# Readout ahead of the state's update in a chunked retention layer with two dense layers behind it

## The edit

In each chunk the calls of `read_out` and `renew` on TensorE change places. Decayed k of a chunk waits on GpSimd for the update of two chunks before, and so do the loads of k and v; before, y of that chunk, made behind its update, was enough for both.

```diff
             def load_kv(g):
                 if g >= EARLY + 1:
                     sp.wait_ge(y_done, g - 2 + 1)
+                    sp.wait_ge(update_done, updates(g - 2))
...
             def decay_k(g):
                 if g % NC < NC - 1:
                     pool.wait_ge(*landed(g, 2))
+                    if g >= 2:
+                        pool.wait_ge(update_done, updates(g - 2))
...
                 if g > 1:
                     score(g)
                 read_state(g)
+                read_out(g)
                 renew(g)
-                read_out(g)
...
                     if layer == 0 and g < CHUNKS:
                         read_state(g)
+                        read_out(g)
                         renew(g)
-                        read_out(g)
                     to_model(layer, 0, f)
```

## What the kernel has to compute

```
state = gamma * state + k_t (outer) v_t          # per head, gamma = 1 - 2**(-5-h)
y_t   = scale * q_t @ state                      # B=2, H=8, S=768, D=64
x     = y as [1536 tokens, 512]
x     = softplus(x @ w_in) @ w_out               # 512 -> 2048 -> 512
out   = (h * clip(h + 3, 0, 6) / 6) @ w_out2,  h = x @ w_in2
```

## Where the time went without the edit

| what | value |
|---|---|
| time, median of 3 | 556.06 us (555.72 to 557.18) |
| the profiled execution's time, and its span | 557.2 us, 555.4 us |
| TensorE matmul busy | 547.7 us, 99% of the span |
| VectorE busy | 393.5 us, 71% |
| ScalarE busy | 276.4 us, 50% |
| GpSimd busy | 180.2 us, 32% |
| TensorE's share of the chain that ended last | 97% |

### Profiler output for the unedited kernel

How to read it: one execution, slowest core, us unless ns; L and a number is a source line. 1 busy time by engine, 2 the same in 40 slices (tenths; PEclk the granted TensorE clock), 3 DMA queues, 4 the chain that set the end, 5 groups by cost and what they waited for, 6 DMA issues and landing times.

```text
span 555.4 us, 7888 instructions
## 1 busy us (share of the span) xinstructions
PE 547.7 (99%) x2944; PEld 450.9 (81%) x2944; DVE 393.5 (71%) x604; ACT 276.4 (50%) x455; POOL 180.2 (32%) x208
## 2 busy tenths in 40 slices
PE   7999999999999999999999999999999999999997
PEld 6777777888888888888888888888888888888886
DVE  2666576788887777777657576778778888877653
ACT  1564454776878777767213432544444434334211
POOL 2722310007666665510000000007667776610000
PEclk8999999999999999999999999999999999999999
DMA  8666542232221122222233323232224112221522
GB/s 303 266 222 196 189 138 73 77 114 73 80 76 60 56 74 77 77 77 56 96 113 114 114 77 113 77 114 70 82 77 147 52 68 77 76 78 46 182 76 77
DMA packets 24902, 58.46 MB, mean 105 GB/s; under 512 B 2080, under 2 KB 2080, under 8 KB 24864
## 3 DMA queue, kind: packets, MB, share of 16 engines
q1 hardware_dynamic: 24864, 57.95, 32.0%
HBM read 54.79 MB, written 3.15 MB: 104 GB/s over the span
## 4 chain that ended last, share of the span: by engine, by line
PE 97%; DMA 1%; DVE 0%; issue 0%; SPq 0%; ACT 0%; DVEq 0%
PE psum L955 31%; PE psum L956 30%; PE psum L957 30%; PE psum L896 2%; PE psum L949 2%; DMA qk_lead<-qk_in 1%; PE psum L936 1%; PE psum L916 1%; PE psum L1018 1%; SPq L341 0%; DVE probs_lead L681 0%; DVE w_in L656 0%; DVE x_lo L705 0%; ACT g_c L589 0%; DVEq L679 0%
## 5 line engine op out<-in xcount | busy, mean ns | idle before, releaser
L955 PE MATMUL psum<-g_hi,w_out 128*128 128x512 f32 x384 | 150.2, 391 | 0.0
L956 PE MATMUL psum<-g_lo,w_out 128*128 128x512 f32 x384 | 149.5, 389 | 0.0
L957 PE MATMUL psum<-g_hi,w_out 128*128 128x512 f32 x384 | 149.4, 389 | 0.0
L788 DVE TENSOR_TENSOR sums_h<-psum,sums_h 128x512 f32<-128x512 f32 x96 | 64.5, 686 | 44.4 <-PE psum L957 44.4
L453 POOL TENSOR_TENSOR sums<-stage 128x256 f32<-128x256 f32 x16 | 15.4, 960 | 240.7 <-DMA stage<-weights_in 240.7
L955 PE MATMUL psum<-form_hi,w_in 128*128 128x512 f32 x224 | 87.1, 389 | 0.0
L956 PE MATMUL psum<-form_lo,w_in 128*128 128x512 f32 x224 | 87.1, 389 | 0.0
L957 PE MATMUL psum<-form_hi,w_in 128*128 128x512 f32 x224 | 87.1, 389 | 0.0
L955 PEld LDWEIGHTS psum<-g_hi,w_out 128*128 128x128 f32 x384 | 72.1, 188 | 16.0 <-issue 1.2
L957 PEld LDWEIGHTS psum<-g_hi,w_out 128*128 128x128 f32 x384 | 72.1, 188 | 14.9
L956 PEld LDWEIGHTS psum<-g_lo,w_out 128*128 128x128 f32 x384 | 72.1, 188 | 14.7
(11 more groups left out here) (99 smaller groups left out, 783.6 us busy)
## 6 DMA issues: line engine op xcount, KB each, us to landing
stage<-weights_in SPq DMA_DIRECT2D x80, 512.0 KB, 3.8
qk<-qk_in SPq DMA_DIRECT2D x16, 256.0 KB, 3.6
kv<-kv_in SPq DMA_DIRECT2D x6, 512.0 KB, 4.0
qk_lead<-qk_in SPq DMA_DIRECT2D x8, 256.0 KB, 6.8
kv_lead<-kv_in SPq DMA_DIRECT2D x4, 512.0 KB, 8.4
out_t<-raw_b SPq DMA_DIRECT2D x8, 256.0 KB, 4.6
out_t<-g_c SPq DMA_DIRECT2D x4, 256.0 KB, 2.1
table<-table_in SPq DMA_DIRECT2D x1, 518.0 KB, 6.4
```

Source lines behind the costliest of these rows:

```text
L788: dve.tensor_tensor(to, a, b, op).then_inc(combined, 1)
L955: pe.matmul(to, w[0], x[0], start=start, stop=False)
L956: pe.matmul(to, w[0], x[1], start=False, stop=False)
L957: return pe.matmul(to, w[1], x[0], start=False, stop=stop)
```

## Timing with the edit

The kernel needs nearly the same time, 0.20% more.

With the change the kernel takes 557.36 us (median of 20 runs), and the kernel before 555.96 us (20 runs beside them). The ratio is 1.0020, with a 95% interval of 1.0012 to 1.0028: slower by 0.7 to 1.6 us.

The account below looks back on a forecast made before the run. TensorE, busy 99% of the span, was taken to set the time. The swap's direct sum is zero; two lead delays of about 0.44 us add about 0.9, giving 557.0 us, range 555.9 to 558.4.

Parts of the forecast that it names:

- two delays of 0.44 us each: Lead chunks 2, 3 and 4 each make the next scores about 0.44 us late; two delays reach the first hidden product, about +0.9 us.
- The size of one delay: In chunk 2 the readout waits for both mask halves, ends near 19.75, update near 20.27; next scores about 0.44 us late.
- The third delay: Last of the lead delays (chunks 2 to 4): falls largely under the 0.63 us the first hidden product already waits for a weight split.
- No loss in chunks 5 to 11: From chunk 5 on, a hidden block precedes the readout and the state read already waits for masks: the readout waits for nothing new.
- The state copy of chunk 6: VectorE's copy at 46.63 moves up to the update, about 1.0 us later; 1.35 of idle time before its next operation absorbs it.
- The new waits on the update: Loads and decayed k, now waiting on the update, are held by about half a microsecond at most, ahead of need.
- The way to be slower that did not happen: Later states push the activation chain 0.2 to 0.3 us in each of seven later chunks, about 558.6 us; slower beyond 0.3%: 0.18.

## Review

### Why the prediction was right

The prediction was 557.0 us, +0.9 us from two delays of 0.44 us each; the kernel took 557.36 us, 0.7 to 1.6 us more than the one before.

**The main cause.** In the lead chunks (those that run one behind the other, before the dense layers) TensorE now meets the readout before VectorE has masked the first half of that chunk's scores, and stands idle for 0.38 us in each of the chunks 2 to 4. Before, the state's update filled this time. From one chunk's scores to the next it takes 3.70 instead of 3.24 us. With the new order in the lead alone the kernel had the whole loss (557.56 us against 556.30, ratio 1.0013 to 1.0046), and the stretch from the scores of chunk 2 to the first hidden product (the first matmul of the dense layers) was 11.34 us as with the whole change (11.33), against 10.41 before. When the readouts took the masked scores of the chunk before, which were long made, the order being the new one, that stretch was 10.29 us; the time of that kernel, 556.44 us with a ratio of 0.9998 to 1.0032, is too uncertain to decide by itself. The 0.92 us that the stretch grew lie inside the measured 0.7 to 1.6.

**The size of one delay.** Forecast 0.44 us, measured 0.46. It was put together as a wait of 0.27 us for the first mask half and one of about 0.13 for the second. The split was different: measured from the scores, the readout began 0.45 us later than the update had before (0.38 of it is the wait that the trace names), and the second half was hardly held again. The sum came out all the same, because what counts is when the second half can start. It starts about 0.05 us behind the end of VectorE's second mask in both kernels, and 2.65 us after the scores. Before, the update was done by then, and the next scores came 0.59 us later; now the update comes behind, and they come 1.05 us later. The Trainium skill, in "TensorE: Matmul & The Clock Gate", under "The mechanism" of packing small matmuls, says that matmuls are done in strict order. The traces agree: the update, whose inputs were ready, started behind the waiting readout each time (decayed k of chunk 2 was made by 15.88 us, its readout waited until 17.22, and the update came at 18.21).

**Two delays and not three.** The first hidden product already waited 0.63 us for a weight split (weights parted into a high and a low part) that VectorE does behind the masks of chunk 4. The third delay should vanish there. It did: that wait fell to 0.17 us, and the product started 3.93 us after the scores of chunk 4 before and after. So +0.92 us reached the dense layers, where 0.9 was forecast.

**No loss in chunks 5 to 11.** These chunks run inside the first dense layer. There a hidden product stands between scores and readout, and the read of the state had waited for the masks already. With the new order in these chunks alone the kernel took 556.29 us against 556.30 (ratio 0.9986 to 1.0016, which by itself would still hold a loss of 0.9 us), and its trace shows no new wait of TensorE behind the first hidden product. The state copy of chunk 6 came late, as forecast, and took 0.97 of the 1.35 us of idle time behind it. That was nearer to its end than the prediction's one chunk showed: in chunk 7 all of the 1.14 us was used, and a wait of 2.00 us for TensorE one step later took the rest.

**The new waits on the update.** The forecast said that they would hold loads by half a microsecond at most. The traces show no such shift: the load of k and v for chunk 9 was issued 2.83 us before the scores of chunk 8 before the change and 2.81 after it, and decayed k of chunk 4 was made 3.3 us before its update. The old wait was on y, which was then made last; now the update is made last, at the same place.

**The way to be slower that did not happen.** Later states were to push the activation chain by 0.2 to 0.3 us in each of seven chunks, to 558.6 us. After the change TensorE's trace has one such wait, 0.55 us before the scores of chunk 9, and it came from a landing: weights issued at 56.09 us took 6.07 us to arrive, where the kernel before had them 4.8 us after their issue at 56.95. It was absent with the new order in the lead alone, with it in chunks 5 to 11 alone, and with the whole order but without the wait for the masks. No second execution of the kernel as changed was profiled, so how often it happens, and why that landing was slow, is open.

### What to carry to other kernels

When two blocks of a busy engine's queue change places, the work stays the same, and the sum is made by asking of each block when its last input arrives and what had filled that time: here 0.52 us of update hid the end of a 1.29 us mask. Then follow the delay to the next wait that existed already, for it pays off part of it (0.46 of 1.38 us here). For an effect of two parts in a thousand, compare stretches between two events of the same engine, since starts of single executions differ by more than the effect: in the five traces of this case the scores of chunk 2 began between 14.72 and 17.76 us, and the times of the five executions, from 555.31 to 559.89 us, stand in the same order as these starts.

### What the hardware showed that was not expected

In the runs with the lead alone and without the wait for masks, TensorE waited 1.09 us in chunk 5, against 0.50 and 0.24 elsewhere. VectorE's timeline with the lead alone shows the length behind it:

```profile
35.91 0.69 DVE L763 TENSOR_TENSOR g_lo<-lin,g_hi 128x512 fp32r<-128x512 f32 x1
36.52 1.53 DVE L667 TENSOR_TENSOR w_out<-stage,w_out 128x512 fp32r<-128x512 f32 x1
37.98 1.27 DVE L690 TENSOR_TENSOR probs<-psum,table 128x512 f32<-128x512 f32 x2
```

GpSimd's timeline of the same run:

```profile
36.42 1.09 POOL L440 TENSOR_TENSOR k_dec<-kv,table 128x512 f32<-128x512 f32 x1 [8.79 <-DMA kv<-kv_in]
```

The split of weights took 1.53 us where it takes 0.68 otherwise. It began 0.10 us after GpSimd's decayed k, and the masks of chunk 5 stand right behind it. The same happened without the wait for masks (1.53 us from 34.38, GpSimd from 34.12), and to other splits with both inputs in SBUF (1.41 us at 50.07 after the change, GpSimd from 49.89). The Trainium skill, "SBUF — State Buffer", under "Who interferes with whom", says that a VectorE operation with two SBUF inputs contends with a GpSimd operation that reads SBUF, and that one with at most one SBUF input does not (outside modes that take both ports). The traces agree with it: these are splits with both inputs in SBUF, and the masks, with one input in PSUM, kept their 1.29 us beside GpSimd's operations in the lead.

In these traces it was GpSimd's operation that became longer when the two started together or the split was first. After the change, in chunk 5:

```profile
33.80 0.68 DVE L667 TENSOR_TENSOR w_out<-stage,w_out 128x512 fp32r<-128x512 f32 x1
...
33.79 1.60 POOL L440 TENSOR_TENSOR k_dec<-kv,table 128x512 f32<-128x512 f32 x1 [8.84 <-DMA kv<-kv_in]
```

Here the split kept its 0.68 us, and GpSimd's decayed k took 1.60 us where it takes 1.04 in the lead. That was read from the traces, and no run here took GpSimd's operation away. In all five traces this operation of GpSimd's starts when k and v of chunk 6 land, at another moment of the split in each. Where it hit, TensorE's wait in chunk 5 was 0.6 us longer than in the kernel before; how often it hits in the executions that were not profiled isn't known. It does not explain the change: in the trace of the whole change that wait was 0.24 us.
